# The order of work around the hand-over from the first to the second expert, in a kernel of attention and two expert layers

## The diff under test

No instruction is added or taken away; the order on ACT, DVE and PE changes in three places. (a) In expert 0, the splitting of quad 2's mixed weights moves into quad 1, behind `keep_p1` on ACT and `make22` on DVE; `set_t3` and `set_low(4)` (and ACT's `set_his` of operand 4) move from ahead of the fourth quad to behind it. (b) The plain weights of expert 1's first quad are split ahead of chunks 4 and 5 of the second weights, the mixed ones ahead of chunks 6 and 7; they were split behind chunk 7. (c) Four rounds of the router instead of three run within the first down stage, and the rest move forward by a quad, so that the last `over_tokens` stands ahead of the fourth quad of expert 1 instead of behind it.

```diff
--- before.py
+++ after.py
@@ -862,11 +862,12 @@
                 act.wait_ge(p4_done, u + 1)
                 nc.scalar.activation(hid(0, n, C21), bank(Z_BANK[n], TOK), ACT.Relu).then_inc(hi21, 1)
 
-            def quad(i, n, after=lambda: None, chunks=True):
+            def quad(i, n, after=lambda: None, chunks=True, between=lambda: None):
                 u = quad2(i, n)
                 if n:
                     hide12(u - 1, n - 1)
                 keep_p1(u, n)
+                between()
                 if chunks:
                     dn_chunk_hi(i, 2 * n)
                 hide11(u, n)
@@ -944,25 +945,25 @@
 
             quad(0, 0, after=lambda: up_plain_hi(quad2(0, 2), 2))
             set_his(Y2, range(0, 2))
-            up_mixed_hi(quad2(0, 2), 2)
-            quad(0, 1, after=lambda: up_plain_hi(quad2(0, 3), 3))
+            quad(0, 1, after=lambda: up_plain_hi(quad2(0, 3), 3), between=lambda: up_mixed_hi(quad2(0, 2), 2))
             set_his(Y2, range(2, 3))
             quad(0, 2, after=lambda: up_mixed_hi(quad2(0, 3), 3), chunks=False)
-            set_his(Y2, range(3, 5))
+            set_his(Y2, range(3, 4))
             for slot in (2, 3):
                 act.wait_ge(staged[slot], stagings(slot, Y2, 7))
             quad(0, 3, chunks=False)
             hide12(quad2(0, 3), 3)
-            set_his(Y2, range(5, 7))
+            set_his(Y2, range(4, 6))
             hide22(quad2(0, 3), 3)
             exp_logits()
+            set_his(Y2, range(6, 7))
+            up_plain_hi(quad2(1, 0), 0)
             dn_chunk_hi(0, 4)
             dn_chunk_hi(0, 5)
             hide21(quad2(0, 3), 3)
+            up_mixed_hi(quad2(1, 0), 0)
             dn_chunk_hi(0, 6)
             dn_chunk_hi(0, 7)
-            up_plain_hi(quad2(1, 0), 0)
-            up_mixed_hi(quad2(1, 0), 0)
             for n in (1, 2):
                 up_plain_hi(quad2(1, n), n)
                 up_mixed_hi(quad2(1, n), n)
@@ -1303,9 +1305,9 @@
                 low22(u, 3)
                 low21(u, 3)
 
-            def outputs(i, e, order, last=False, before=lambda m: None):
+            def outputs(i, e, order, last=False, before=lambda m: None, first=False):
                 before(0)
-                if not last:
+                if not last and not first:
                     up_mixed_lo(quad2(i + 1, 0), 0)
                 add_out(i, e, order, 0)
                 add_out(i, e, order, 1)
@@ -1440,7 +1442,7 @@
                 over_rows(r + 1)
 
             def router_in_down(m):
-                if 2 <= m <= 4:
+                if m >= 2:
                     round_of_router(m - 1)
 
             def scale_first(m):
@@ -1458,9 +1460,8 @@
 
             quad(0, 0, after=lambda: up_plain_lo(quad2(0, 2), 2))
             set_low(Y2, 0)
-            up_mixed_lo(quad2(0, 2), 2)
             set_low(Y2, 1)
-            quad(0, 1, after=lambda: up_plain_lo(quad2(0, 3), 3))
+            quad(0, 1, after=lambda: up_plain_lo(quad2(0, 3), 3), between=lambda: up_mixed_lo(quad2(0, 2), 2))
             copy_gate(2)
             max_over_rows()
             set_t1(Y2)
@@ -1468,33 +1469,33 @@
             quad(0, 2, after=lambda: (max_over_row(), up_mixed_lo(quad2(0, 3), 3)), chunks=False)
             set_low(Y2, 3)
             set_t2(Y2)
-            set_t3(Y2)
-            set_low(Y2, 4)
             quad(0, 3, chunks=False)
             low12(quad2(0, 3), 3)
             negate_max()
+            set_low(Y2, 4)
+            set_t3(Y2)
+            make22(quad2(0, 3), 3)
+            set_low(Y2, 5)
             set_t4(Y2)
-            set_low(Y2, 5)
-            set_low(Y2, 6)
-            make22(quad2(0, 3), 3)
             low22(quad2(0, 3), 3)
             over_rows(0)
+            set_low(Y2, 6)
+            up_plain_lo(quad2(1, 0), 0)
             dn_chunk_lo(0, 4)
             dn_chunk_lo(0, 5)
             low21(quad2(0, 3), 3)
             round_of_router(0)
+            up_mixed_lo(quad2(1, 0), 0)
             dn_chunk_lo(0, 6)
             dn_chunk_lo(0, 7)
-            up_plain_lo(quad2(1, 0), 0)
-            outputs(0, 0, 0, before=router_in_down)
+            outputs(0, 0, 0, before=router_in_down, first=True)
             quad(1, 0, after=lambda: up_plain_lo(quad2(1, 3), 3))
-            round_of_router(4)
+            round_of_router(5)
             quad(1, 1, after=lambda: up_mixed_lo(quad2(1, 3), 3))
-            round_of_router(5)
+            round_of_router(6)
             quad(1, 2)
-            round_of_router(6)
+            over_tokens(ROUNDS - 1)
             quad(1, 3, after=lambda: up_plain_lo(quad2(2, 0), 0))
-            over_tokens(ROUNDS - 1)
             down(1, 1, 0, before=scale_ahead)
             for order in range(PAIRS):
                 i0 = E * order
@@ -1748,7 +1749,7 @@
                     out_bank_free(0, m)
                     for n in range(QUADS):
                         down_part(0, m, (n,))
-                        if (m, n) in ((3, 2), (4, 2), (5, 2)):
+                        if (m, n) in ((3, 2), (4, 2), (5, 1)):
                             sum_partitions(m - 1)
 
             pe.wait_ge(ident_made, 2)
@@ -1804,9 +1805,9 @@
             quad(set_b, quad2(0, 3), 3, lambda p: spread_max() if p == 6 else None)
             first_down()
             pe.wait_ge(out_done, 4)
-            quad(set_b, quad2(1, 0), 0)
-            for n in range(1, QUADS):
-                quad(set_b, quad2(1, n), n, lambda p: sum_partitions(4 + n) if p == 6 else None)
+            for n in range(3):
+                quad(set_b, quad2(1, n), n, lambda p: sum_partitions(5 + n) if p == 6 else None)
+            quad(set_b, quad2(1, 3), 3)
             pe.wait_ge(sink, 7 * ROUNDS)
             down(1)
             for order in range(PAIRS):
```

## What the kernel has to compute

```python
def _moe2_ref(x, w_gate, w1, w2):          # x 2304 x 512, 8 experts, w1[e] 512 x 1024, w2[e] 1024 x 512
    logits = x @ w_gate
    logits = logits - logits.max()
    P = np.exp(logits)
    for _ in range(8):
        P /= P.sum(1, keepdims=True) + 1e-09
        P /= P.sum(0, keepdims=True) + 1e-09
        P *= N / E
    out = np.zeros((N, D), dtype=np.float32)
    for e in range(E):
        h = np.maximum(x @ w1[e], 0.0)
        ye = h @ w2[e]
        out += P[:, e:e + 1] * ye
    return out
```

## The kernel as it stood

| | before |
|---|---|
| median of 3 runs | 2001.57 us (2000.43 to 2003.35) |
| the profiled execution | 2001.77 us, span 2000.1 us |
| PE busy | 1958.1 us (98%) |
| DVE busy | 1240.9 us (62%) |
| ACT busy | 854.1 us (43%) |
| POOL busy | 627.4 us (31%) |
| PE's share of the chain that ended last | 79% |

### Its profile

The page is one execution under the profiler, slowest core; times in us unless marked ns, Lnnn a source line. Parts: engine busy times, 40 slices in busy tenths (PEclk is TensorE's granted clock), DMA queues, the critical chain, the costliest instruction groups (busy, mean ns, idle before and its releaser), DMA issues.

```text
span 2000.1 us, 31797 instructions
## 1 busy us (share of the span) xinstructions
PE 1958.1 (98%) x11251; PEld 1798.2 (90%) x11251; DVE 1240.9 (62%) x1893; ACT 854.1 (43%) x1545; POOL 627.4 (31%) x829
## 2 busy tenths in 40 slices
PE   7899999999989999999999999999999999999999
PEld 6899999999778899998889988999889998899988
DVE  6887787887775456554565545655456555555553
ACT  5755555555333334433344333443334433344431
POOL 6621212122233333333233333333333333333330
PEclk9999999999999999999999999999999999999999
DMA  9622222234321122221522212222152221222211
GB/s 212 132 60 69 59 69 59 66 126 148 136 74 64 56 70 73 73 65 61 194 85 74 68 58 63 73 73 73 52 199 79 75 73 52 72 71 71 70 62 42
DMA packets 118203, 167.79 MB, mean 84 GB/s; under 512 B 33392, under 2 KB 66672, under 8 KB 118128
## 3 DMA queue, kind: packets, MB, share of 16 engines
q1 hardware_dynamic: 98288, 113.42, 19.0%
q0 software_dynamic: 18240, 52.97, 8.1%
q10 hardware_dynamic: 1600, 0.39, 0.1%
HBM read 151.01 MB, written 15.73 MB: 83 GB/s over the span
## 4 chain that ended last, share of the span: by engine, by line
PE 79%; DVE 6%; issue 4%; ACT 3%; POOL 3%; DMA 3%; SPq 1%; POOLq 0%; DVEq 0%; ACTq 0%
PE ps L1564 12%; PE ps L1691 12%; PE ps L1692 12%; PE ps L1690 12%; PE ps L1566 12%; PE ps L1565 12%; PE ps L1637 2%; PE ps L1638 2%; PE ps L1639 2%; DMA up_raw<-in_moe_w 1%; DVE up_lo L1077 1%; DVE up_lo L1082 1%; ACT up_hi L729 1%; POOL up_raw L613 1%; DMA up_raw<-in_moe_w_in 1%
## 5 line engine op out<-in xcount | busy, mean ns | idle before, releaser
L1564 PE MATMUL ps<-set_b,up_hi 128*128 128x384 f32 x1456 | 490.9, 337 | 12.0 <-DVE kept L1110 4.2
L1566 PE MATMUL ps<-set_b,up_lo 128*128 128x384 f32 x1456 | 487.7, 335 | 0.0
L1565 PE MATMUL ps<-set_b,up_hi 128*128 128x384 f32 x1456 | 487.6, 335 | 0.0
L588 POOL DMA_DIRECT2D up_raw<-in_moe_w x276 | 199.8, 728 | 457.1 <-DVE up_lo L1082 425.2
L1564 PEld LDWEIGHTS ps<-set_b,up_hi 128*128 128x128 f32 x1456 | 273.8, 188 | 20.2 <-DVE kept L1110 6.4
L1565 PEld LDWEIGHTS ps<-set_b,up_hi 128*128 128x128 f32 x1456 | 273.8, 188 | 3.0
L1566 PEld LDWEIGHTS ps<-set_b,up_lo 128*128 128x128 f32 x1456 | 273.7, 188 | 0.0
L1296 DVE SCALAR_TENSOR_TENSOR acc<-ps,P,acc 128x512 f32<-128x512 f32 x126 | 94.5, 750 | 285.2 <-PE ps L1692 285.2
L725 ACT ACTIVATE up_hi<-up_raw 128x768 fp32r<-128x768 f32 x120 | 101.1, 843 | 365.0 <-DMA up_raw<-in_moe_w 312.4
L1690 PE MATMUL ps<-dn_hi,h_hi 128*128 128x512 f32 x576 | 224.2, 389 | 3.7 <-DVE P L1434 3.0
L607 POOL TENSOR_TENSOR up_raw<-up_raw 128x256 f32<-128x256 f32 x120 | 88.8, 740 | 441.4 <-DVE up_lo L1077 441.4
(11 more groups left out here) (134 smaller groups left out, 3412.7 us busy)
## 6 DMA issues: line engine op xcount, KB each, us to landing
dn_raw<-in_moe_w SPq DMA_DIRECT2D x192, 256.0 KB, 2.6
up_raw<-in_moe_w POOLq DMA_DIRECT2D x92, 256.0 KB, 3.1
up_raw<-in_moe_w POOLq DMA_DIRECT2D x184, 128.0 KB, 2.8
dn_raw<-in_moe_w_out SPq DMA_DIRECT2D x48, 256.0 KB, 2.7
xs<-ring SPq DMA_DIRECT2D x28, 384.0 KB, 3.0
set_b<-xs SPq DMA_DIRECT2D x12, 768.0 KB, 5.6
up_raw<-in_moe_w_in SPq DMA_DIRECT2D x24, 256.0 KB, 2.7
up_raw<-in_moe_w_in SPq DMA_DIRECT2D x48, 128.0 KB, 2.8
```

The lines of the kernel that those rows point to most:

```text
L588: pool.dma_start(up_raw[:, at * 256:at * 256 + width].rearrange("p (k f) -> p k f", f=128), w1_v[ds(e, 1), :, kt, f * 128:(f + 1) * 128].r ...
L1564: nc.tensor.matmul(dst, ah, bh, start=first and kt == 0, stop=False, skip_group_check=True)
L1565: nc.tensor.matmul(dst, ah, bl, start=False, stop=False, skip_group_check=True)
L1566: last = nc.tensor.matmul(dst, al, bh, start=False, stop=kt == 1, skip_group_check=True)
```

## Measured

Change in run time: -0.21%.

The changed kernel took 1999.87 us, the median of 12 runs (1995.72 to 2003.37), against 2002.46 us of the kernel before in the same comparison (12 runs, 2000.43 to 2006.36). The ratio is 0.9979, with a 95% interval of 0.997 to 0.9989: 4.2 us faster, between 2.2 and 6.0 us.

What follows compares the result with a forecast made beforehand. PE, busy almost throughout, was taken to bound the kernel; only its waits could come back. Router 3.0, second expert's weights 5.5 and small waits 1.5 summed to 10 us: 2001.6 to 1991.5 us, range 1987.5 to 1996.5 us.

Steps and rivals of the forecast that it cites:

- the third: Small waits inside expert 0, for sums behind split weights and operands: 3 us back, 1.5 us of it lost again.
- the weights' term: Second expert's first weights: plain split some 5 us earlier, perhaps 4 us left at chain's end; 5.5 of 6.7 us back.
- The clock's share of the term: Second expert, the 10 us after 560 to 570 us: clock at 0.83 of full, counted as worth 1.7 us.
- Its own way to the other side: First down stage: delayed chunks 4 to 7 stall PE several microseconds, its clock falls, weights gain nothing; 2003 us, slower 0.04.

## Looking back

### Why the forecast was less than half right

The change has three parts: in the router, one more of its rounds runs within the first down stage and the last division comes a quad earlier; the second expert's first weights are split ahead of four chunks of second weights instead of behind them; and inside the first expert, splits and the work on two operands of a later pair were moved. The forecast was 10 us: 3.0 us for a wait of TensorE (PE) before the second down stage, which the router's part removes, 5.5 us for the second expert's first weights, and 1.5 us for small waits in the first expert. Measured were 4.2 us (2.2 to 6.0), a median of 1999.87 us, where a range up to 1996.5 us had been given. The direction was right, the size was not: two of the three steps failed, the second in size and the third in sign. Times "from the mark" are counted from one GpSimd instruction ahead of the change, the same in all kernels.

**The gain is the router's, and the main cause of it is the wait that went.** With the router's part of the change alone the kernel took 0.9967 of its time before (0.9956 to 0.9979), 6.6 us less; the interval overlaps that of the full change (0.9979, 0.997 to 0.9989). Two things make it up in the trace, where PE came to the second down stage 3.98 us earlier. PE had waited 2.96 us for the last division over tokens, and with the division a quad earlier it waits for it no more. And the fourth quad of the second expert has one router round less on VectorE: from p5 of quad 1 to the second down stage PE took, without that wait, 22.96 us before and 21.97 us in the changed kernel, 0.99 us less. The forecast had only the first of these, 3.0 us of 3.95 us. It looked at the wait and not at what else the moved round had held up. VectorE was busy for 9.2 to 9.5 of 10 us in these quads, and about 1.6 us of its work went from the fourth one (a round of 2.30 us went, and the last division, 0.67 us, came in its place); 0.99 us of that came back to PE.

**The first step that failed is the weights' term: 5.5 us were forecast, and with this part alone 3.0 us came** (0.9985 of the time before, 0.9973 to 0.9997; 2.95 us in the trace at the second down stage). In the full change only 0.9 us of it was left where PE needs the weights. The forecast had said that some 4 of 5 us of lead would remain at the end of the chain of load, split, mix, split. The first split did come 4.7 us earlier. Here is the lead at each split, that is, by how much it came earlier than before the change, from the traces and counted from the mark:

| VectorE's split of the second expert's weights | lead, changed kernel | lead, weights' part alone |
|---|---|---|
| quad 0, plain | 4.68 | 6.81 |
| quad 0, mixed | 2.99 | 5.12 |
| quad 1, plain | 1.03 | 2.57 |
| quad 1, mixed | 1.55 | 2.56 |
| quad 2, plain | 1.35 | 2.54 |
| quad 2, mixed | 0.73 | 2.54 |
| quad 3, plain | 0.89 | 2.95 |

The first line differs by 2.1 us because in the full change the work on the two operands now stands ahead of the first split. In both, 1.7 us of lead goes at quad 0's mixed weights: their split stands behind two chunks of the second weights and behind the router's round 0. In the changed kernel ScalarE had done its half of them at 535.44 us, and VectorE came to them at 536.46 us. Another 2.0 us in the changed kernel, 2.6 us with the part alone, goes at quad 1's plain weights. Here VectorE first does a router round, which waits for a sum that PE makes only after its third output tile (VectorE idled 0.79 us for it), and PE's order was not changed. The forecast took the rounds for small delays between the splits. The round here is a tie to PE's own progress, and a chain that is ahead of PE is brought back to it there. This is read from the traces; no run moved this round or its sum. With the weights' part alone the slow load of these weights, 6.8 us instead of 4.25 us, came last, 0.64 us after the round had ended, so 0.64 us of its 2.6 us are the load's.

In the changed kernel the load was a second suspect, and was cleared there. The load of quad 1's weights took 6.2 us there, and 4.25 us before; two 256 KB chunks for the next stage were loaded at once with it (DMA share 1.05 between 540 and 542 us). With these chunks held back the share fell to 0.26 and the load took 5.3 us, so they account for 0.9 of the 2.0 us and the rest is open, but the split began at 61.69 us from the mark, as with them, because the router's round ended only then, and the time was the same, 0.9979 of before. That the collision is possible although the weights are issued by GpSimd and the chunks by SyncE is what the Trainium skill says in "DMA: Bandwidth & Descriptors", section "Issuing engines are not separate DMA queues": all issuers end on the same 16 DMA engines and interleave. The share of 1.05 and the longer load agree.

With three router rounds left out besides, the chain from quad 0's to quad 3's first split became 1.25 us shorter (37.90 against 39.15 us), still 2.5 us longer than before the change. So the later rounds took a part, and the larger loss lay ahead of them.

**The wait that the weights' term was to remove is a matter of VectorE's order.** PE waited 2.9 us before and 2.8 us after for a sum that stands on VectorE behind the split of quad 3's weights. With the sum put ahead of that split, it was made 3.5 us before the split and PE's wait for it vanished, but PE then waited 2.2 us for the router's next round, which stands behind the same split, and was past its waits in that quad no earlier than in the changed kernel (92.52 against 92.33 us from the mark). It came to the second down stage 1.3 us later, in an execution in which the granted clock was 0.70 between 570 and 580 us, against 1.00 in the changed kernel, so that this loss is not shown to be the order's. Whether that kernel as a whole is faster was not settled: 0.9965 (0.9952 to 0.9978) and 0.9979 (0.997 to 0.9989) overlap.

**The clock's share of the term was worth nothing.** 1.7 us of the 6.7 us that the forecast saw there was a granted clock of 0.83 between 570 and 580 us. From p5 of quad 1 to the end of the quads PE took 22.96 us before, with this drop, and 22.94 us with the weights' part alone, at full clock: VectorE set the pace of these quads, and a slower PE only waited less.

**The second step that failed is the third, and it had the wrong sign.** The forecast had 3 us back inside the first expert and 1.5 us of it lost again. The operands' part alone, that is the moves inside the first expert, made the kernel slower: 1.0016 of its time before (1.0005 to 1.0028), 3.2 us more. The sums of quad 1 did come 2.7 us earlier there (12.79 against 15.49 us from the mark), but the split of mixed weights now stood behind them, the buffer was free later, and a new wait of 2.2 us for the next sum appeared; at the fourth quad nothing of it was left (35.39 against 35.19 us). And 1.9 us of VectorE's work on two operands moved from ahead of the fourth quad, where VectorE was then idle for 2.3 us in one piece, to behind it, where the second weights' chunks wait: chunk 4 was split 47.41 us after the mark instead of 45.60 us, and PE's waits in the first down stage went from 0.7 to 2.2 us. In this execution the granted clock was also 0.83 between 540 and 550 us (0.50 from 544 to 546 us, behind the longest of these waits, 1.70 us), and PE came to the second expert 3.2 us later than before, so a part of the loss in this trace is the clock's. In the full change, where a split of first weights stands ahead of it as well, chunk 4 was split at 48.22 us, and PE waited 1.5 us. The forecast counted an early sum as a gain without following what it pushed back. Its own way to the other side, a stall of several microseconds in this down stage with a fall of the clock behind it, did not come in the changed kernel: the wait grew by 0.8 us and the clock stayed at 1.00.

How much of the 4.2 us each part has in the full change is known from single traces only: at the start of the second down stage the parts alone give -3.98, -2.95 and +1.41 us, together -5.5 us, and the full change -4.85 us. Against the forecast the router's part gave 1.0 us more, the weights' 2.5 us less and the operands' 2.9 us less, and that is the way from 10 us to 5.5 us. The times alone give 6.6 and 3.0 us less and 3.2 us more, with intervals of 2.2 to 2.4 us to either side. That the weights' 2.95 us and the operands' loss meet in the 0.9 us is worked out from these, not measured by an experiment of its own with the two together.

### What to carry to other kernels

A lead in a serial chain is worth what is left of it at the last tie to the engine that bounds the kernel. Before counting it, list what each in-order engine does between the links, and ask of each such thing whom it waits for: here a small sum that PE makes at a fixed point of its own program brought the chain back. A wait of the bounding engine that stands alone, on work that can move ahead as a block, was the safer thing to count here, and work taken off the second-busiest engine, where that was over nine tenths full, gave a part of its time besides. Moving work behind a stage needs a look at both places: idle time where it left is no gain, and delay where it arrives is a loss.

### What the runs showed of the hardware

A drop of the granted clock cost nothing, 0.8 or 1.6 us, by where it fell. It cost nothing in the quads where VectorE set the pace (22.96 us with a clock of 0.83 over 10 us, 22.94 us at full clock). In the changed kernel, which has a router round less there, the same quads took 21.97 us at full clock and 22.78 us in the kernel with the chunk loads held back, where the clock was 0.66 from 570 to 580 us and 0.50 in the lowest of it. The wait of 3.0 us for P stood in three of the kernels; after it the clock stayed full in the kernel before, and dropped to 0.83 over 10 us with the weights' part alone and with the operands' part alone. From the end of that wait to the first output of the second down stage it took 12.02 us in the first, 13.61 and 13.63 us in the others. With the weights' part alone this is the window:

```profile
590.00:600.00 10.00, 6.61 (x24) 5.34 (x24) 5.89 (x12) 3.90 (x8) 1.46 (x2) 0.83 0.16 55
```

Why the clock dropped after the same wait in two profiled executions and not in the third is open.

VectorE and GpSimd slowed each other where they overlapped. In the changed kernel GpSimd's mixing at 532.10 us took 1.11 us, against 0.74 us before the change, and VectorE's two splits of chunks at 531.94 us took 1.82 us, against 1.27 us for the pair before the change. The pair in the changed kernel and then before:

```profile
531.94 1.82 DVE L1088 TENSOR_TENSOR dn<-dn_raw,dn 128x512 fp32r<-128x512 f32 x2
```

```profile
526.90 1.27 DVE L1087 TENSOR_TENSOR dn<-dn_raw,dn 128x512 fp32r<-128x512 f32 x2
```

The Trainium skill, "SBUF — State Buffer", section "SBUF: two separate sides", says that the two engines share one pair of SBUF ports, which one of them holds for a whole instruction when VectorE's has two SBUF inputs and GpSimd's reads SBUF, as is the case here. The lengthening agrees with it. It is part of the 1.7 us that the chain lost at quad 0; how large a part was not measured by itself.
